# Row sums of two token groups alternate between two banks, each bank is emptied by one scaling, GpSimd adds the halves, and TensorE warms up ahead of the first product

## The edit

Groups 0 and 1 of a block go to banks 0 and 1 in even blocks and to banks 6 and 7 in odd blocks; groups 2 and 3 keep banks 2 and 3. One operation scales all 384 columns of a bank into SBUF: ScalarE for groups 0 and 2, VectorE for 1 and 3. In the next block, groups 2 and 3 are scaled after the half of slice 1, groups 0 and 1 after that of slice 2. GpSimd adds the two halves into `y_all`, except for groups 2 and 3 of the last block, which VectorE adds. The multiplication for the test on the experts stands before the last scalings and its reduction behind them. TensorE's warm-up, 10 products in place of 12, stands ahead of the waits for the weights of the logits, and the wait for the first product is gone from there.

```diff
@@ -299,6 +299,14 @@
         def gate_bank(q):
             return bank[(6, 0, 2, 3)[q]]
+
+        def y_bank(par, s):
+
+            return bank[(6 + s if par else s) if s < 2 else s]
+
+        def y_scaled(s):
+
+            return (y_dve if s % 2 else y_act)[:, s // 2, :]
         def rows_count(blk, fc, s=B - 1):
...
@@ -498,11 +510,39 @@
                     nc.gpsimd.tensor_tensor(w2s[:, v, D:2 * D], w2e[:, v, :], w2s[:, v, 0:D].bitcast(F32),
                                             ALU.subtract).then_inc(w2_lo[k], 1)
+            def y_sum(b, n, s, last):
+
+                blk = n * NBLK + b
+                first_two = s < 2 if last else s >= 2
+                pool.wait_ge(y_dve_sb if s % 2 else y_act_sb, 2 * blk + (1 if first_two else 2))
+                row = y_all[:, (b * B + s) * D:(b * B + s + 1) * D]
+                v = y_scaled(s)
+                if isinstance(n, int):
+                    nc.gpsimd.tensor_tensor(row, v[:, 0:D], v[:, D:2 * D], ALU.add).then_inc(y_sb, 1)
+                else:
+                    k = (n - 1) * YP + b * B + (s if last else (s + 2) % B)
+                    nc.gpsimd.tensor_tensor(row, row, v[:, 0:D], ALU.add).then_inc(y_add, 1)
+                    pool.wait_ge(y_add, k + 1)
+                    nc.gpsimd.tensor_tensor(row, row, v[:, D:2 * D], ALU.add).then_inc(y_sb, 1)
+
+            def y_sums(lo, hi, n):
+                for b in range(lo, hi):
+                    for s in (2, 3, 0, 1):
+                        y_sum(b, n, s, False)
+
+            def y_last(n):
+                for s in range(2):
+                    y_sum(NBLK - 1, n, s, True)
+
             cut(0, 0)
             w2_cut(0)
             cut(1, 0)
+            y_sums(0, BQ, 0)
             cut(2, 0)
+            y_sums(BQ, 2 * BQ, 0)
             cut(3, 0)
+            y_sums(2 * BQ, NBLK - 1, 0)
+            y_last(0)
             pool.wait_ge(m_flag, 1)
             mixed = pool.value_load(e0i[0:1, 1:2], min_val=0, max_val=1)
             with pool.If(mixed > 0):
...
@@ -645,19 +689,19 @@
             def gs_high(n, k):
                 act.wait_ge(gs_ps, NG * n + k + 1)
-                nc.scalar.copy(gs[:, k * GW:(k + 1) * GW], p_y[k][:, 0:GW]).then_inc(gs_hi, 1)
-
-            def y_low(b, par, n, s):
-
-                act.wait_ge(rows_ps, rows_count(n * NBLK + b, FC - 1, s))
-                if s == 0:
-                    act.wait_ge(g_coef, n * NBLK + b + 1)
-                    wait_for(act, y_sb, (n * NBLK + b) * B)
-                nc.scalar.mul(y_lo[:, s, :], p_y[s][:, D:2 * D], coef[:, par, s:s + 1]).then_inc(ylo_sb, 1)
-
-            def y_high(par):
-
-                nc.scalar.mul(y_hi[:, :], p_y[B - 1][:, 0:D], coef[:, par, B - 1:B]).then_inc(yhi_sb, 1)
+                nc.scalar.copy(gs[:, k * GW:(k + 1) * GW], p_gs[k][:, 0:GW]).then_inc(gs_hi, 1)
+
+            def y_scale(b, par, n, s):
+
+                blk = n * NBLK + b
+                act.wait_ge(rows_ps, rows_count(blk, FC - 1, s))
+                act.wait_ge(g_coef, blk + 1)
+                if isinstance(n, int):
+                    wait_for(act, y_sb, b * B)
+                else:
+                    act.wait_ge(y_sb, n * YP + b * B)
+                    act.wait_ge(y_tail, n * 2)
+                nc.scalar.mul(y_scaled(s), y_bank(par, s)[:, 0:2 * D], coef[:, par, s:s + 1]).then_inc(y_act_sb, 1)
             def hi_half(b, fc, n):
                 i = (n * NBLK + b) * FC + fc
...
@@ -668,13 +712,11 @@
             def run_pass(n):
                 def step(b, par, first, last):
                     for fc in range(FC):
-                        if fc == 1 and not first:
-                            for s in range(B - 1):
-                                y_low(b - 1, 1 - par, n, s)
                         hi_half(b, fc, n)
                         if fc == 1 and not first:
-                            y_low(b - 1, 1 - par, n, B - 1)
-                            y_high(1 - par)
+                            y_scale(b - 1, 1 - par, n, 2)
+                        if fc == 2 and not first:
+                            y_scale(b - 1, 1 - par, n, 0)
                         if fc < 2 and first and isinstance(n, int):
                             w2_high(n, fc + 1)
                             gs_high(n, fc + 2)
...
@@ -683,9 +725,8 @@
                         if fc == 3 and not first and isinstance(n, int):
                             gate_exps(b)
                     if last:
-                        for s in range(B):
-                            y_low(b, par, n, s)
-                        y_high(par)
+                        y_scale(b, par, n, 0)
+                        y_scale(b, par, n, 2)
                 block_loop(act, step)
...
@@ -820,11 +861,10 @@
                     nc.tensor.matmul(P_TOP, rep[:, :], neg_top[:, :], start=True, stop=True).then_inc(nt_ps, 1)
             pe.wait_ge(c_ready, 5)
+            keep_warm(10, p_logT)
             pe.wait_ge(rep_ready, 8)
             pe.wait_ge(ph_in, 64)
             pe.wait_ge(one_set, 1)
-            pe.wait_ge(tap, 1)
-            keep_warm(12, p_logT)
             chunk_loop(pe, step)
...
@@ -933,23 +973,28 @@
                 for s in range(B):
                     if first and fc == 0:
                         pe.wait_ge(gs_lo, NG * n + s + 1)
-                    if fc == 0 and s < B - 1:
-                        wait_for(pe, y_sb, (n * NBLK + b - 1) * B + s + 1)
-                    elif fc == 0:
-                        wait_for(pe, yhi_sb, n * NBLK + b)
-                    nc.tensor.matmul(p_y[s][:, 0:2 * D], h_hi[:, fc % 4, s * P:(s + 1) * P], w2s[:, fc, :],
+                    if fc == 0:
+                        blk = n * NBLK + b
+                        freed = y_dve_sb if s % 2 else y_act_sb
+                        if s < 2:
+                            wait_for(pe, freed, 2 * (blk - 1))
+                        else:
+                            wait_for(pe, freed, 2 * blk - (0 if first else 1))
+                    nc.tensor.matmul(y_bank(par, s)[:, 0:2 * D], h_hi[:, fc % 4, s * P:(s + 1) * P], w2s[:, fc, :],
                                      start=(fc == 0), stop=False)
-                    mm = nc.tensor.matmul(p_y[s][:, D:2 * D], h_lo[:, fc % 4, s * P:(s + 1) * P], w2s[:, fc, 0:D],
+                    mm = nc.tensor.matmul(y_bank(par, s)[:, D:2 * D], h_lo[:, fc % 4, s * P:(s + 1) * P], w2s[:, fc, 0:D],
                                           start=False, stop=(fc == FC - 1))
                     if fc == FC - 1 or s == B - 1:
                         mm.then_inc(rows_ps, 1)
             def run_pass(n):
-                wait_for(pe, y_sb, n * NBLK * B)
+                wait_for(pe, y_act_sb, 2 * n * NBLK)
+                wait_for(pe, y_dve_sb, 2 * n * NBLK)
+
                 def slot_weights(k):
                     pe.wait_ge(w1e_in[k // 2], 16 * (n + 1))
                     for a in range(2):
-                        mm = nc.tensor.matmul(p_y[k][:, 0:GW], so[:, a].rearrange("p r m -> p (r m)"),
+                        mm = nc.tensor.matmul(p_gs[k][:, 0:GW], so[:, a].rearrange("p r m -> p (r m)"),
                                               w1e[:, a, k * GW:(k + 1) * GW], start=(a == 0), stop=(a == 1))
                     mm.then_inc(gs_ps, 1)
...
@@ -1342,33 +1389,42 @@
                 nc.vector.scalar_tensor_tensor(h_lo[:, fc % 4, :], p_h[fc % 2][:, :], 0.0, h_hi[:, fc % 4, :].bitcast(F32),
                                                ALU.max, ALU.subtract).then_inc(lo_sb, 1)
-            def y_row(b, par, n, s):
-
-                i = (n * NBLK + b) * B + s
-                dve.wait_ge(ylo_sb, i + 1)
-                row = y_all[:, bass.ds((b * B + s) * D, D)]
-                to, done = (row, y_sb) if isinstance(n, int) else (y_acc[:, s, :], y_add)
+            def y_scale(b, par, n, s):
+
+                blk = n * NBLK + b
+                dve.wait_ge(rows_ps, rows_count(blk, FC - 1, s))
+                dve.wait_ge(g_coef, blk + 1)
                 if isinstance(n, int):
-                    if isinstance(b, int) and b == 0 and s == 0:
-                        dve.wait_ge(so_ps, 1)
+                    wait_for(dve, y_sb, b * B)
                 else:
-                    wait_for(dve, y_add, i - NBLK * B)
-                if s < B - 1:
-                    nc.vector.scalar_tensor_tensor(to, p_y[s][:, 0:D], coef[:, par, s:s + 1], y_lo[:, s, :],
-                                                   ALU.mult, ALU.add).then_inc(done, 1)
+                    dve.wait_ge(y_sb, n * YP + b * B)
+                    dve.wait_ge(y_tail, n * 2)
+                nc.vector.tensor_scalar(y_scaled(s), y_bank(par, s)[:, 0:2 * D], coef[:, par, s:s + 1], None,
+                                        ALU.mult).then_inc(y_dve_sb, 1)
+
+            def y_tail_sum(n, s):
+
+                b = NBLK - 1
+                blk = n * NBLK + b
+                dve.wait_ge(y_dve_sb if s % 2 else y_act_sb, 2 * blk + 2)
```

(72 more changed lines are left out.)

## What the kernel has to compute

```
w = softmax(weight_gen, axis=-1)                       # B, S, 8 heads, 7 taps
x = sum_k w[..., k] * x_pad[:, s + k]                  # causal, 14336 tokens x 192
logits = x @ phi                                       # 32 slots
slot_in = softmax(logits, axis=0).T @ x
slot_out[e] = relu(slot_in[e] @ w1[e]) @ w2[e]         # 8 experts, F = 1024
x = softmax(logits, axis=1) @ slot_out
e_idx = argmax(x @ w_gate, axis=1)                     # second mixture
gate = softmax(x @ w_gate)[e_idx]; eom = sigmoid(x @ w_output_gate)
out = gate * eom[e_idx] * (relu(x @ h_w1[e_idx]) @ h_w2[e_idx])
```

## The kernel as it stood

| | before |
|---|---|
| median of three runs | 551.62 us (551.41 to 551.76) |
| profiled execution: time, span | 551.34 us, 549.5 us |
| PE busy | 526.1 us (96%) |
| VectorE busy | 440.3 us (80%) |
| ScalarE busy | 276.9 us (50%) |
| GpSimd busy | 154.1 us (28%) |
| granted TensorE clock, mean | 0.996 |

### Profiler output for the unedited kernel

One profiled execution on the slowest core, in us unless ns is written; L12 is line 12 of the kernel. 1 busy time (PEld: TensorE's weight loads), 2 busy tenths in 40 slices (PEclk: granted clock), 3 DMA queues, 4 the chain that ended last, 5 costly groups with the idle time before them and its releaser, 6 DMA issues.

```text
span 549.5 us, 12632 instructions
## 1 busy us (share of the span) xinstructions
PE 526.1 (96%) x4064; PEld 475.2 (86%) x4064; DVE 440.3 (80%) x933; ACT 276.9 (50%) x645; POOL 154.1 (28%) x81
## 2 busy tenths in 40 slices
PE   2999999999999999999999999999999999999994
PEld 1889999899999568999998999988999999999994
DVE  6889999999999556677778777788777777777875
ACT  2143444444544644555565555565555565555652
POOL 5968888888782201200002000002000000000000
PEclk9999999999999999999999999999999999999998
DMA  8546557776320894420000700001700001000011
GB/s 254 175 160 191 177 182 220 240 208 196 117 102 1 265 216 116 109 85 30 29 29 29 191 29 29 29 29 45 177 29 29 29 29 58 29 29 29 30 58 34
DMA packets 36393, 55.46 MB, mean 101 GB/s; under 512 B 3212, under 2 KB 29068, under 8 KB 34696
## 3 DMA queue, kind: packets, MB, share of 16 engines
q1 hardware_dynamic: 36240, 54.76, 32.5%
q10 hardware_dynamic: 120, 0.28, 0.2%
HBM read 36.68 MB, written 11.01 MB: 87 GB/s over the span
## 4 chain that ended last, share of the span: by engine, by line
PE 87%; ACT 4%; DVE 3%; DMA 2%; issue 2%; ACTq 0%; SPq 0%; POOL 0%; DVEq 0%; POOLq 0%
PE bank L940 31%; PE bank L716 20%; PE bank L942 13%; PE bank L923 9%; PE bank L747 3%; PE bank L758 3%; PE bank L765 2%; ACT xcT L546 2%; ACT y_lo L656 2%; PE bank L784 1%; PE bank L859 1%; DVE y_all L1357 1%; PE bank L880 1%; DMA x_raw<-in_x 1%; DMA w2e<-in_moe_w 1%
## 5 line engine op out<-in xcount | busy, mean ns | idle before, releaser
L940 PE MATMUL bank<-w2s,h_hi 128*128 128x384 f32 x896 | 275.1, 361 | 1.4 <-DVE gs L1325 0.2
L942 PE MATMUL bank<-w2s,h_lo 128*128 128x192 f32 x896 | 224.4, 250 | 0.0
L1342 DVE SCALAR_TENSOR_TENSOR h_lo<-bank,h_hi 128x512 fp32r<-128x512 f32 x224 | 154.9, 692 | 42.5 <-ACT h_hi L666 35.1
L666 ACT ACTIVATE h_hi<-bank 128x512 fp32r<-128x512 f32 x224 | 135.5, 605 | 103.8 <-PE bank L923 103.8
L940 PEld LDWEIGHTS bank<-w2s,h_hi 128*128 128x128 f32 x896 | 168.7, 188 | 15.9 <-DVE y_all L1357 6.9
L942 PEld LDWEIGHTS bank<-w2s,h_lo 128*128 128x128 f32 x896 | 170.3, 190 | 8.2
L1060 DVE TENSOR_TENSOR prod<-x_raw,bank 128x1536 f32<-128x1536 f32 x70 | 119.8, 1745 | 1.4 <-DMA x_raw<-in_x 1.0
L716 PE MATMUL bank<-ident,prod 128*128 128x128 f32 x1020 | 118.6, 273 | 0.0
L716 PEld LDWEIGHTS bank<-ident,prod 128*128 128x128 f32 x1020 | 112.0, 140 | 5.5 <-issue 4.5
L923 PE MATMUL bank<-cT,gs 128*128 (+1 forms) x224 | 93.2, 417 | 1.5 <-DVE h_lo L1342 1.5
L450 POOL TENSOR_TENSOR prod<-x_raw,w_pool 128x1536 f32<-128x1536 f32 x28 | 79.3, 2833 | 27.0 <-DVE w_pool L1045 20.0
(11 more groups left out here) (130 smaller groups left out, 387.1 us busy)
## 6 DMA issues: line engine op xcount, KB each, us to landing
x_raw<-in_x SPq DMA_DIRECT2D x13, 1344.0 KB, 5.8
out<-y_all SPq DMA_DIRECT2D x27, 384.0 KB, 2.3
sw<-in_moe_w SPq DMA_DIRECT2D x8, 768.0 KB, 8.5
cT<-eT_hi SPq DMA_DIRECT2D x32, 112.0 KB, 2.3
cT<-eT_lo SPq DMA_DIRECT2D x32, 112.0 KB, 2.3
w_raw<-in_weight_gen SPq DMA_DIRECT2D x14, 224.0 KB, 7.9
sw2b<-in_moe_w SPq DMA_DIRECT2D x1, 3072.0 KB, 18.9
sw2a<-in_moe_w SPq DMA_DIRECT2D x2, 768.0 KB, 7.6
```

What stands on the lines that cost most here:

```text
L666: nc.scalar.activation(h_hi[:, fc % 4, :], p_h[fc % 2][:, :], ACT.Relu).then_inc(hi_sb, 1)
L940: nc.tensor.matmul(p_y[s][:, 0:2 * D], h_hi[:, fc % 4, s * P:(s + 1) * P], w2s[:, fc, :], start=(fc == 0), stop=False)
L942: mm = nc.tensor.matmul(p_y[s][:, D:2 * D], h_lo[:, fc % 4, s * P:(s + 1) * P], w2s[:, fc, 0:D], start=False, stop=(fc == FC - 1))
L1342: nc.vector.scalar_tensor_tensor(h_lo[:, fc % 4, :], p_h[fc % 2][:, :], 0.0, h_hi[:, fc % 4, :].bitcast(F32), ALU.max, ALU.subtract).then_ ...
```

## A guess before measuring

TensorE was taken as the limit in the expert pass, with VectorE full in the convolution. Gains of 7 us at the boundaries, about 4 at the start and about half in the tail sum to 11.5 us: 540.0 us, range 534.5 to 545.5.

## Measured

New time over old: 0.9737, so faster.

The changed kernel takes 537.56 us (537.07 to 538.63, four runs) beside 551.51 us (550.33 to 551.76): ratio 0.9737, 95% interval 0.9702 to 0.9772. The profiled execution took 538.63 us, the slowest of the four, with a span of 536.8 us.

A forecast was written before the change was run, and what follows sets the result against it.

The forecast's parts named there:

- 7 us at the boundaries: Expert pass, block boundaries: 0.27 us saved at each of 27 boundaries gives 7 us.
- the spare banks: Block boundary of the expert pass: with alternate banks the first two token groups no longer wait.
- The fourth group's wait: Block boundary of the expert pass: the fourth group waits for VectorE's scaling, so 0.3 to 0.4 us of 0.64 stays.
- The loss before: Block boundary of the expert pass, kernel before: 0.64 us lost 27 times, about 17 us.
- The scaling itself: VectorE's scaling of the fourth group's bank at a block boundary: estimated at 0.52 to 0.56 us for 384 columns.
- The start: Start of the kernel: warming TensorE up earlier gives about 4 us back of VectorE's 6.8 us wait for the first logits.
- The tail: End of the kernel: the changed order of the last scalings gains about half a microsecond.
- The rival: GpSimd's adds delay VectorE or buffer release; half of them on the path add 24 us, 564 us; chance of slower 0.04.

## Looking back

### Why the prediction was right, and where its sizes were off

**The main cause.** The kernel became 14.0 us faster (551.51 to 537.56 us) for two reasons that add up. TensorE's warm-up left the path: with that alone the kernel before took 546.29 us, 5.2 us less. The other 8.7 us come from the block boundary of the expert pass, where TensorE waited for its row-sum banks: the mean boundary slice fell from 1.94 to 1.51 us beside 1.37 us of an ordinary one, 27 times 0.436, or 11.8 us. The pass as a whole became 10.8 us shorter (10.6 us against the kernel with the warm-up alone), because the other slices took 1.0 us more, and the tail gave some of it back. The prediction added up 7 us at the boundaries, 4 at the start and 0.5 in the tail, 11.5 in all. That its 540.0 us came within 2.5 us is partly luck: the first two terms were too small by 6.0 us together, and the other slices, which it left out, and the tail, which it took for a gain, gave part of that back.

**What of the boundary did it.** The prediction took the spare banks for the cause: two groups no longer wait, and one is left. The runs narrow this down. In the kernel before, two steps empty each bank, one on ScalarE and one on VectorE, though those of groups 0 to 2 already stand ahead of the halves of slice 1. TensorE's weights for group 0 wait for the second step, and those for group 3 again (the boundary of 404.06 in the kernel before; L656 and L660 are ScalarE's steps, L1357 is VectorE's):

```profile
403.49 1.05 ACT L656 ACTIVATE y_lo<-bank,coef 128x192 f32<-128x192 f32 x3 [1.01 <-PE bank L942]
...
404.07 1.07 DVE L1357 SCALAR_TENSOR_TENSOR y_all<-bank,coef,y_lo 128x192 f32 x3 [0.71 <-ACT y_lo L656]
...
404.54 0.19 PEld L940 LDWEIGHTS bank<-w2s,h_hi 128*128 128x128 f32 x1 [0.38 <-DVE y_all L1357]
...
405.20 0.45 ACT L660 ACTIVATE y_hi<-bank,coef 128x192 f32<-128x192 f32 x1
...
405.70 0.19 PEld L940 LDWEIGHTS bank<-w2s,h_hi 128*128 128x128 f32 x1 [0.21 <-ACT y_hi L660]
```

With the alternating banks alone the kernel took 550.91 us, since the whole wait moved to the last two groups, 0.40 and 0.21 us, whose banks were still emptied in two steps. With one scaling per bank, but four banks and the scalings behind the halves of slice 1, it took 550.05 us, warm-up included, which is 3.8 us more than with the warm-up alone, and its boundary slices were 2.09 us. With one scaling per bank on the same four banks, and three of the scalings moved ahead of those halves, it took 539.04 us: 7.3 of the 8.7 us that are not the warm-up's. GpSimd's adds are no part of it: with all but two of them moved to VectorE the kernel took 537.62 us. So the cause is that each bank is emptied by one operation of about 0.6 us that ends by about the time TensorE wants the bank. Spare banks are one way to get there with scalings that stand behind the halves; an earlier place is another, with four banks. Whether the spare banks are worth the last 1.5 us in that comparison stays open, as the intervals, 0.975 to 0.9799 and 0.9702 to 0.9772, overlap. In the traces they are worth 3.3 us at the boundaries (mean slices of 1.63 and 1.51 us), but the other slices take 1.5 us more in the changed kernel. Whether the two-step scaling with group 3's moved ahead as well would have done it too wasn't tried.

**The fourth group's wait, predicted at 0.3 to 0.4 us.** The mechanism was right: group 3 waits for VectorE's scaling behind the low half. The size was not: 0.15 us in the loop, and none in three boundaries outside of it. I had put the scaling's end at 2.5 to 2.7 us after the `hidden` product of 402.70 in the old trace; in the new trace it came 2.46 us after the product in the same place (393.05 to 395.51). And TensorE wanted the bank 2.36 us after it, as an unhindered boundary shows (504.27 to 506.63, in the last section), and not 2.3 us after. So the lateness is a small difference of two large sums, and errors of about 0.1 us on both sides of it are why 7 us were predicted at the boundaries and 11.8 us found. The loss before was read a little high too: 0.64 us is that of the longer of two kinds of boundary that alternate, and the mean of all 27 is 0.58 us, 15.5 us in all and not 17. The scaling itself was estimated at 0.52 to 0.56 us and took 0.61 us. It starts 0.09 us before the low half ends (394.90 and 394.99), so that adding durations end to end counts too much here.

**The start, predicted at 4 us.** Right in kind and slightly low: 5.2 us by the medians of the kernel with the warm-up alone, and a pass that begins 4.3 to 4.5 us earlier in the traces. VectorE's wait for the first logits went from 6.8 to 2.4 us, which is 4.4 us.

**The tail, predicted to gain half a microsecond.** This step failed. From the last `hidden` to the end of the span the profiled executions show 11.0 us before and 13.4 us after. The reduction for the test on the experts now stands behind the last scalings and adds, and the flag, the test's result, follows it: it ends 6.7 us after the last `hidden`, where it ended 5.7 us after. That is 1.0 us of the 2.4. With the reduction ahead of the scalings again the flag ended 6.1 us after, and the kernel took 536.81 us, not separable from 537.56 us. The other 1.4 us lie between the flag and the end of the span: 6.7 us in this execution, the slowest of its four, beside 5.3 us before and 4.9 to 5.6 us in the traces of the six other variants. What filled that stretch isn't settled.

**The rival, GpSimd's adds in the way at 564 us.** It didn't come about, though an add took 0.60 us and not the 0.43 us estimated. With the adds moved to VectorE the kernel took 537.62 us, the same. But the adds aren't free of effect, and the convolution could hardly show it, since VectorE's products there read a bank and only one tile in SBUF. VectorE's small operations with both inputs in SBUF did get longer beside them (shape, duration min/median/max in ns), first in the changed kernel, then with the adds on VectorE:

```profile
L1289 DVE TENSOR_TENSOR gsh<-gl,gmax x28: 193/503/602, 202.8 to 519.0; 128x32 f32<-128x32 f32 x28
```

```profile
L1279 DVE TENSOR_TENSOR gsh<-gl,gmax x28: 191/193/194, 202.4 to 517.6; 128x32 f32<-128x32 f32 x28
```

The median goes from 503 ns to 193 ns when GpSimd is left out. The low half, which reads a bank and one tile in SBUF, stayed at 691 ns. The Trainium skill, "SBUF — State Buffer", section "Who interferes with whom", says that a VectorE instruction with two inputs in SBUF contends with a GpSimd instruction that reads SBUF, and one with at most one such input, outside of VectorE's two-port modes, doesn't. The traces agree, with these numbers. The stretched operations lie in the slices behind the boundary, where VectorE has time.

**Where 1.0 us came back.** Twice in the pass GpSimd splits the next quarter of the token weights. In the changed kernel that work follows its adds, and so meets other operations of VectorE (timeline of the changed kernel, the split, VectorE's operation and TensorE's wait):

```profile
295.69 2.11 POOL L503 TENSOR_TENSOR eT_lo<-logit,eT_hi 128x896 fp32r<-128x896 f32 x1
...
296.50 1.35 DVE L1302 TENSOR_TENSOR ohs<-gv,gvm 128x32 f32 x1
...
298.51 0.51 PE L963 MATMUL bank<-cT,gs 128*128 x1 [0.57 <-DVE h_lo L1389]
```

An operation that takes 0.19 us elsewhere takes 1.35 us, the next low half is late, and TensorE waits for it. In the kernel before the same split held up another operation, at a place that cost less:

```profile
296.80 1.68 DVE L1297 TENSOR_TENSOR gcm<-ogs,oh 128x32 f32<-128x32 f32 x1
```

The slices stretched around the two splits lost 1.8 us before and 2.7 us in the changed kernel, which is most of the 1.0 us.

### What to carry to other kernels

Where an array is held up at a block boundary, list for each accumulation bank when it comes free and when it is wanted: the last to come free sets the loss, and freeing the others moves the wait without shortening it. One operation that empties a bank whole, placed so that it ends in time, was worth 7 to 9 us here, with or without spare banks; spare banks alone were worth nothing, and the one operation in a late place on four banks cost 3.8 us. Work that an array needs once, such as a warm-up, belongs in time in which it waits for its first data anyway, and here that was kept to the end; the other limiting engine of that stretch, VectorE, had been waiting for the array too (6.8 us, then 2.4).

### What the runs showed that I had not expected

The rest of 0.15 us at a boundary is there only in the loop. At the three boundaries written out, blocks 1, 26 and 27, the slices take 1.36 or 1.37 us. One of them in the changed kernel:

```profile
504.27 0.41 PE L963 MATMUL bank<-cT,gs 128*128 x1
...
504.72 0.60 ACT L710 ACTIVATE h_hi<-bank 128x512 fp32r<-128x512 f32 x1 [0.77 <-PE bank L963]
...
505.35 0.69 DVE L1389 SCALAR_TENSOR_TENSOR h_lo<-bank,h_hi 128x512 fp32r<-128x512 f32 x1 [0.68 <-ACT h_hi L710]
...
505.96 0.61 DVE L1402 TENSOR_SCALAR y_dve<-bank,coef 128x384 f32<-128x384 f32 x1
...
506.63 0.19 PEld L983 LDWEIGHTS bank<-w2s,h_hi 128*128 128x128 f32 x1
```

From `hidden` to the high half it is 0.45 us here and 0.53 us in the loop, and from the high half's end to the low half 0.03 us and 0.12 us. These 0.17 us, on engines whose waits and addresses come from the loop's register, are about as much as the group's weights are late (0.15 us). In the loop the trace has register operations of 0.04 us on VectorE between its instructions, one of them at 394.21, between the high half's end and the low half; at the boundary written out there is none. That the register is the whole reason is inferred from the two places and was not tested.
